# Fused WKV attention and two MLPs on one core: attention grouped by batch instead of by head pair, with the first MLP begun at 256 tokens

**Trace summary.** How to read it: one execution, slowest core, us unless ns; L and a number is a source line. 1 busy time by engine, 2 the same in 40 slices (tenths; PEclk the granted TensorE clock), 3 DMA queues, 4 the chain that set the end, 5 groups by cost and what they waited for, 6 DMA issues and landing times.

```text
span 1175.9 us, 22255 instructions
## 1 busy us (share of the span) xinstructions
PE 1113.1 (95%) x8248; PEld 953.7 (81%) x8248; DVE 673.6 (57%) x1772; ACT 495.1 (42%) x1002; POOL 86.8 (7%) x73
## 2 busy tenths in 40 slices
PE   4778999999999999999999999989999999999996
PEld 4667788878887878788788888878999999999995
DVE  5997777677766776777776522353333333333332
ACT  4554555554454445444544442332333332333321
POOL 2762000000000000000000031121000000000000
PEclk9787999999998999999999999999999999999999
DMA  4531111211111111111110042020201001010100
GB/s 152 165 89 34 36 35 35 64 35 35 40 58 35 40 42 57 39 41 49 60 40 16 1 142 73 28 81 1 54 1 54 1 8 48 1 54 0 27 0 27
DMA packets 61305, 52.73 MB, mean 45 GB/s; under 512 B 27152, under 2 KB 55952, under 8 KB 61200
## 3 DMA queue, kind: packets, MB, share of 16 engines
q1 hardware_dynamic: 61200, 51.32, 14.6%
HBM read 41.88 MB, written 9.44 MB: 44 GB/s over the span
## 4 chain that ended last, share of the span: by engine, by line
PE 78%; DVE 13%; issue 4%; ACT 2%; SPq 1%; DMA 1%; DVEq 0%; ACTq 0%
PE psum L705 22%; PE psum L707 22%; PE psum L706 21%; DVE att L1228 4%; PE psum L647 3%; PE psum L576 3%; PE psum L645 2%; PE psum L567 2%; DVE g_lo L1316 1%; PE psum L653 1%; DVE rd L1198 1%; SPq L379 1%; PE psum L582 1%; DVE kd L1204 1%; ACT rz L878 1%
## 5 line engine op out<-in xcount | busy, mean ns | idle before, releaser
L705 PE MATMUL psum<-x_hi,w_hi 128*128 128x512 f32 x720 | 290.0, 403 | 0.0
L707 PE MATMUL psum<-x_hi,w_lo 128*128 128x512 f32 x720 | 285.6, 397 | 0.0
L706 PE MATMUL psum<-x_lo,w_hi 128*128 128x512 f32 x720 | 285.2, 396 | 0.0
L1379 DVE SCALAR_TENSOR_TENSOR g_full<-psum,g_full 128x512 f32<-128x512 f32 x96 | 66.4, 692 | 186.9 <-ACT g_full L1088 186.9
L1316 DVE TENSOR_TENSOR g_lo<-g_full,g_hi 128x512 fp32r<-128x512 f32 x168 | 124.9, 743 | 80.5 <-ACT g_hi L853 79.8
L853 ACT CAST g_hi<-g_full 128x512 fp32r<-128x512 f32 x168 | 104.4, 622 | 138.4 <-DVE g_full L1379 70.2
L707 PEld LDWEIGHTS psum<-x_hi,w_lo 128*128 128x128 f32 x720 | 136.9, 190 | 30.1
L705 PEld LDWEIGHTS psum<-x_hi,w_hi 128*128 128x128 f32 x720 | 137.7, 191 | 27.7 <-issue 3.4
L706 PEld LDWEIGHTS psum<-x_lo,w_hi 128*128 128x128 f32 x720 | 137.4, 191 | 24.8
L1088 ACT ACTIVATE g_full<-psum 128x512 f32<-128x512 f32 x96 | 57.5, 599 | 199.8 <-PE psum L707 199.8
L705 PE MATMUL psum<-w_hi,g_hi 128*128 128x384 f32 x384 | 130.9, 341 | 7.4 <-DVE g_lo L1316 7.4
(11 more groups left out here) (124 smaller groups left out, 1467.3 us busy)
## 6 DMA issues: line engine op xcount, KB each, us to landing
stage<-in_moe_w_out SPq DMA_DIRECT2D x7, 768.0 KB, 4.6
vt<-in_v SPq DMA_DIRECT2D x48, 96.0 KB
vn<-in_v SPq DMA_DIRECT2D x48, 96.0 KB, 4.5
x_scratch<-x_out SPq DMA_DIRECT2D x18, 256.0 KB, 2.1
x_in<-x_scratch SPq DMA_DIRECT2D x6, 768.0 KB, 4.5
out_y<-o_sb SPq DMA_DIRECT2D x24, 192.0 KB
rt<-in_r SPq DMA_DIRECT2D x44, 96.0 KB
kt<-in_k SPq DMA_DIRECT2D x44, 96.0 KB
```

Source lines behind the costliest of these rows:

```text
L705: mm(o, a_hi, b_hi, start=first, stop=False, skip_group_check=True)
L706: mm(o, a_hi, b_lo, start=False, stop=False, skip_group_check=True)
L707: return mm(o, a_lo, b_hi, start=False, stop=last, skip_group_check=True)
L1379: nc.vector.scalar_tensor_tensor(g_full[:, f % 2, :], psum[:, 4 + f % 4, :], 0.0, g_full[:, f % 2, :], op0=ALU.max, op1=MUL).then_inc(q_re ...
```

**Timings so far.**

- time, median of 3: 1179.68 us (1172.16 to 1179.82)
- span of the profiled execution: 1175.9 us
- TensorE matmul busy: 1113.1 us (95%), 8248 instructions
- VectorE busy: 673.6 us (57%), 1772 instructions
- ScalarE busy: 495.1 us (42%), 1002 instructions
- chain that ended last: PE 78%, DVE 13%, issue 4%, ACT 2%
- DMA packets: 61305, of which 27152 under 512 B
- instructions in all: 22255

**Computes.**

```python
B, H, S, D = 4, 8, 768, 48
for t in range(S):                       # attention, state is B x H x D x D
    cur = einsum('bhd,bhe->bhde', u * k[t], v[t])
    y[t] = einsum('bhd,bhde->bhe', r[t], state + cur)
    state = w[t][..., None] * state + einsum('bhd,bhe->bhde', k[t], v[t])
x = y as (B*S, H*D)                      # 3072 tokens x 384
x = (sigmoid(x @ w_gate) * (x @ w_val)) @ w_out      # d_ff 1536
out = relu(x @ w_in) ** 2 @ w_out2                   # d_ff 2048
```

**Change tried.** An attention group is now one chunk, one batch and all eight heads (24 groups `n`; heads sit as pairs at partitions 0 and 64). The elementwise 4-step blocks are gone: binary levels of 1 to 16 steps (`level`, `keep`, `pairs`) give the weights inside blocks of 32 steps, `choose` puts them together under masks, and a state is kept for every 32 steps (`key_values`, `states_of`, `results`). Groups 0 and 1 run ahead alone; then the first MLP runs in seven passes, the first two of 256 tokens, with groups 2, 3, 4 in the first pass, 5, 6, 7 in the second and four in each of the next four; the last pass has none. The first MLP's weights come in three thirds, nine pieces, six of which are split while the first pass runs. All engines' loops are unrolled. The second MLP's arithmetic is the same. `view` gives an access pattern of a tile; `banks_of` names PSUM banks.

```diff
--- before.py
+++ after.py
@@ sizes @@
-    J = 4
-    NB = C // J
-    G = H // 2
-    NPAIR = 10
-    LEVELS = (2, 3, 4, 5, 6)
-    HALF = C // 2
+    U = H // 2
+    Q = 32
+    NQ = C // Q
...
+    LEVELS = 5
+    GROUPS = NC * B
+    HALF = TOK // 2
+    PASSES = [(0, 0, HALF), (0, HALF, TOK)] + [(c, 0, TOK) for c in range(1, NC)]
+    NPASS = len(PASSES)
+    SLOTS = 3 * F1
+    EARLY = 2
...
@@ groups and weight pieces @@
+        def groups_of(p):
+            if p < 2:
+                return range(EARLY + 3 * p, EARLY + 3 * p + 3)
+            return range(4 * p, min(4 * p + 4, GROUPS))
+        def slot_table(places):
+            table = {}
+            for p in range(NPASS):
+                groups = list(groups_of(p))
+                if not groups:
+                    continue
+                each = SLOTS // len(groups)
+                for i, n in enumerate(groups):
+                    for ninth, name in places:
+                        slot = i * each + ninth * each // 9
...
+        def first_pieces():
+            rows = moe_w_out.rearrange("(f p) n -> p f n", p=P)
+            for third in range(3):
+                cols = slice(third * F1 // 3 * P, (third + 1) * F1 // 3 * P)
+                for part, src in enumerate((moe_w_gate, moe_w_val)):
+                    yield (src.rearrange("(c p) n -> p c n", p=P)[:, :, cols],
+                           w1_hi[:, part, :, cols], w1_lo[:, part, :, cols])
+                fs = slice(third * F1 // 3, (third + 1) * F1 // 3)
+                yield rows[:, fs, :], w2_hi[:, fs, :], w2_lo[:, fs, :]
...
+        def changed(tile, l):
+            h = 1 << l
+            return view(tile, 0, RK_P, h, [[U * C - h, 2], [2 * h, U * C // (2 * h)], [1, h]])
+        def unchanged(tile, l):
+            h = 1 << l
+            return view(tile, 0, RK_P, 0, [[U * C + h, 2], [2 * h, U * C // (2 * h)], [1, h]])
+        def other_half(tile, l):
...
@@ loads (one batch, all heads; before: one head pair, all batches) @@
+            def load_rkw(n):
+                b, c = n % B, n // B
+                for dst, src in zip(rkw_of(n), (r_nat, k_nat, w_nat)):
+                    sp.dma_start(dst[:, :, 0:D], src[b, c]).then_inc(rkw_in[n % 2], 16)
+            def load_vn(n):
+                b, c = n % B, n // B
+                sp.dma_start(vn[:, n % 2, :, :], v_nat[b, c]).then_inc(vn_in[n % 2], 16)
...
@@ TensorE @@
+            def turn_in(n):
+                if n == 0:
+                    pe.wait_ge(clear_ready, 1)
+                pe.wait_ge(rkw_in[n % 2], 3 * 16 * (n // 2 + 1))
+                if n >= 3:
+                    pe.wait_ge(att_ready, n)
+                    pe.wait_ge(kh_ready, n)
+                elif n == 2:
+                    pe.wait_ge(state_ready, 2 * NQ)
+                for x, bank in zip(rkw_of(n), load_banks_of(n)):
+                    for i in range(U):
+                        last = nc.tensor.transpose(psum[:, bank, i * P:(i + 1) * P],
+                                                   view(x, 0, P, i * 2 * HR, [[1, 2 * HR]]), ident[:, :])
+                    if x is rkw_of(n)[1]:
+                        last.then_inc(rk_turned, 1)
+                last.then_inc(w_turned, 1)
+            def pairs(n):
+                b0, b1, b2 = banks_of(n)
+                pe.wait_ge(decay_ready, done_by(n, LEVELS - 1))
+                pe.wait_ge(kept_ready, done_by(n, LEVELS - 1))
+                pe.wait_ge(ru_ready, n + 1)
+                if n >= 2:
+                    pe.wait_ge(state_ready, NQ * n)
+                    pe.wait_ge(xlo_ready, n)
+                for l in range(LEVELS):
+                    h_ = 1 << l
+                    t = level_of(n, l)
+                    for i in range(U):
+                        for q in range(NQ):
+                            for h in range(2):
+                                at = i * C + q * Q
+                                mm(psum[Q * q:Q * q + Q, (b0, b1)[h], l * 64 + i * 16:l * 64 + i * 16 + 16]
+                                   .rearrange("p (n i) -> p n i", i=h_),
+                                   view(t, HR * h, D, U * C + at, [[1, Q]]),
+                                   view(t, HR * h, D, at + h_, [[2 * h_, 16 // h_], [1, h_]]),
+                                   start=True, stop=True)
+                t = level_of(n, 0)
+                for i in range(U):
+                    for q in range(NQ):
+                        for h in range(2):
+                            at = i * C + q * Q
+                            col = LEVELS * 64 + i * Q
+                            last = mm(psum[Q * q:Q * q + Q, (b0, b1)[h], col:col + Q],
+                                      view(t, HR * h, D, U * C + at, [[1, Q]]),
+                                      view(ru_of(n), HR * h, D, at, [[1, Q]]), start=True, stop=True)
+                last.then_inc(pairs_done, 1)
+                t = level_of(n, LEVELS)
+                for i in range(U):
+                    last = nc.tensor.transpose(psum[:, b2, i * P:i * P + RK_P],
+                                               t[0:RK_P, 1, i * C:(i + 1) * C], ident[0:RK_P, 0:RK_P])
+                last.then_inc(keys_turned, 1)
+            def key_values(n, odd):
+                b0, _, b2 = banks_of(n)
+                if not odd:
+                    pe.wait_ge(kh_ready, n + 1)
+                    pe.wait_ge(att_ready, n + 1)
+                    pe.wait_ge(vn_in[n % 2], 16 * (n // 2 + 1))
+                    if n >= EARLY and n + 1 < GROUPS:
+                        pe.wait_ge(rk_ready, n + 2)
+                        pe.wait_ge(total_ready, n + 2)
+                else:
+                    pe.wait_ge(kv_even_done, n + 1)
+                for i in range(U):
+                    for q, bank in ((odd, b2), (2 + odd, b0)):
+                        for h in range(2):
+                            col = odd * U * D + i * D
+                            last = mm(psum[HR * h:HR * h + D, bank, col:col + D],
+                                      kh_of(n)[Q * q:Q * q + Q, 2 * i + h, :],
+                                      vn[Q * q:Q * q + Q, n % 2, 2 * i + h, :], start=True, stop=True)
+                last.then_inc((kv_even_done, kv_odd_done)[odd], 1)
+            def results(n):
+                bank = banks_of(n)[1]
+                pe.wait_ge(state_ready, NQ * n + NQ - 1)
+                t = level_of(n, LEVELS)
+                def from_state(h):
+                    for i in range(U):
+                        for q in range(NQ):
+                            s = carried[HR * h:HR * h + D, n // B % 2, n % B, i * D:(i + 1) * D] if q == 0 else \
+                                states[HR * h:HR * h + D, q - 1, i * D:(i + 1) * D]
+                            col = (2 * i + h) * D
+                            last = mm(psum[Q * q:Q * q + Q, bank, col:col + D],
+                                      view(t, HR * h, D, i * C + q * Q, [[1, Q]]), s,
+                                      start=(h == 0 and i == 0), stop=False, skip_group_check=True)
+                    return last
+                from_state(0).then_inc(half_done, 1)
+                for i in range(U):
+                    for h in range(2):
+                        for q in range(NQ):
+                            col = (2 * i + h) * D
+                            mm(psum[Q * q:Q * q + Q, bank, col:col + D],
+                               att_of(n)[Q * q:Q * q + Q, h * U + i, :], vn[Q * q:Q * q + Q, n % 2, 2 * i + h, :],
+                               start=False, stop=False, skip_group_check=True)
+                pe.wait_ge(half_done, n + 1)
+                from_state(1).then_inc(y_done, 1)
+            def turn_x(n):
+                bank = banks_of(n)[1]
+                pe.wait_ge(y_ready, n + 1)
+                for i in range(KC):
+                    last = nc.tensor.transpose(psum[:, bank, i * P:(i + 1) * P],
+                                               y_nat[:, i * P:(i + 1) * P], ident[:, :])
+                last.then_inc(x_turned, 1)
+            def stay_awake(count):
+                for _ in range(count):
+                    mm(psum[:, GATE, 0:P], ident[:, :], ident[:, :], start=True, stop=True)
+            def three(o, a_hi, a_lo, b_hi, b_lo, first, last):
...
+            def up(p, f, part):
+                c, lo, hi = PASSES[p]
+                F = p * F1 + f
+                if f == 0 and part == 0:
+                    pe.wait_ge(xlo_ready, tokens_ready(p))
+                if p == 0 and f % 4 == 0:
+                    pe.wait_ge(wlo_ready, 3 * (f // 4) + part + 1)
+                if F > 0:
+                    pe.wait_ge((sig_ready, g_ready)[part], F)
+                cols = slice(f * P, (f + 1) * P)
+                for i in range(KC):
+                    last = three(psum[:, GATE + part, 0:hi - lo], w1_hi[:, part, i, cols], w1_lo[:, part, i, cols],
+                                 x_hi[c % 2][:, i, lo:hi], x_lo[c % 2][:, i, lo:hi], i == 0, i == KC - 1)
```

(151 more changed lines are left out.)

1380 lines of the change are left out of this document (435 added, 945 removed).

**Forecast.** TensorE was taken to bound the kernel where the change acts. Start 55, half passes 80, five tiles of 73, 22 groups of 10, stalls 8 and second MLP 428 summed to 1156 us, range 1110 to 1225.

**After the run.** The kernel now needs 11.3% more time.

| | before | after |
|---|---|---|
| time, median | 1179.75 us (4 runs, 1172.16 to 1181.54) | 1312.14 us (4 runs, 1309.9 to 1312.8) |
| span of the profiled execution | 1175.9 us | 1310.9 us |
| TensorE matmul busy | 1113.1 us, 8248 instructions | 1149.5 us, 18604 instructions |
| VectorE busy | 673.6 us | 507.3 us |
| ScalarE busy | 495.1 us | 420.6 us |

The change makes the kernel slower: the ratio after/before is 1.113, with a 95% interval of 1.110 to 1.116. I had forecast 1156 us.

The account below looks back on a forecast made before the run.

Parts of the forecast that it names:

- shorter start: Before the first MLP: two groups as one interleaved chain, not four one after another; 55 us, under half of 106.5.
- no change per group: Attention group on TensorE: pairs 3.4, transposes 2.0, wider matmuls 2.6 us; 8 us, with waits 10 us as before.
- pace of small matmuls: Pair matmuls on TensorE: 18 ns each, from 0.55 us for 31; 192 a group take 3.4 us.
- The half passes: First MLP's two 256-token passes: same number of matmuls at half width, 80 us for 73, plus groups and stalls.
- 8 us of stalls: Half passes: 8 us added because three groups and the weight splits share 80 us on VectorE.
- The four mixed passes: First MLP passes of 512 tokens with four groups: 73 us of MLP each, 10 us a group.
- The rest: Last first-MLP tile, without groups, 73 us, and the second MLP, 428 us.
- strongest way to be wrong: Groups on TensorE: small matmuls don't overlap or instruction fetch can't keep pace; 15 us a group, 1266 us; no separate chance.
- not be the limit: VectorE loses its block work and isn't the limit, save perhaps in the half passes.

**Why the prediction was wrong.**

I forecast 1156 us, from a shorter start and no change in what an attention group costs TensorE. The kernel took 1312 us, where the kernel before took 1180: slower, where I had given 0.58 to faster.

**The step that failed: "no change per group", 10 us.** The pace of small matmuls was read from a stretch of 62 instructions in the kernel before (0.55 us, 18 ns for two) and carried over to a burst of 384 (192 fp32 matmuls, recorded as two instructions each). Inside a burst the pace was right: 216 instructions ran in 2.00 us, 9.3 ns each. But after 119 to 251 of them TensorE stopped for about 2 us, and then went on in pieces of 128 with a gap of about 2 us before each. A group's pairs and key transposes held the engine for 9.1 us, 4.5 of it in such gaps. The old kernel's longest run of small matmuls had 88 instructions and never met this. A mixed pass (a tile of 512 tokens of the first MLP with four attention groups) took 134 us, 15.2 us a group instead of 10.

**What the gaps are.** Cutting each burst into six parts with wide matmuls between them brought 1319 us to 1241. Leaving out half of the pair matmuls brought 1312 to 1175 us. Doubling the columns of 320 of the 384 matmul instructions changed nothing (1310 us), and neither did leaving out seven eighths of the attention's loads from the fifth group on (1308 us). Issuing 64 instructions six times over in the old, rolled kernel brought the same gaps and the piece of 128, and 1392 us. This is a supply of instructions, in blocks of 256 (128 matmuls and their 128 weight loads), one in 3.5 to 4.0 us while a burst lasts (up to 4.6 us in the rolled kernel). The blocks themselves are in the profile: a DMA queue named "instruction" moved 146 packets of 16 KB in the kernel after and 66 before, one for each 256 matmuls and weight loads, and after each gap TensorE went on 2.2 to 3.0 us after such a packet had started. By the Trainium skill, page "Runtime: NRT & Kernel Launch", section "Instruction fetch mechanics", instructions are fetched in blocks of 256, and the fetch is hidden since the engine issues more slowly than it is supplied. The trace agrees with the block of 256 instructions; it doesn't agree that it is hidden, for 98 us of TensorE's idle time between 100 and 800 us are such waits. Why a block takes 2.2 us or more from the start of its packet until TensorE goes on stays open; that the number of data packets doesn't set it was shown.

**The clock.** After a burst with gaps the 512-column matmuls started 0.43 us apart for 2.7 us, and 0.23 to 0.25 us apart afterwards. The granted clock of the mixed passes was 0.90 with the bursts whole and 0.99 with them cut up. This second cost comes and goes with the gaps; I had no term for it. Leaving out half of the pair matmuls puts it at some 28 us, by an estimate: of the 138 us saved, 42 are the time in which these matmuls run and 68 are gaps.

**Where the 155 us between forecast and span lie.** The start was put at 55 us and measured 64: +9. The half passes (the first two passes of the first MLP, of 256 tokens each) with six groups and 8 us of stalls were put at 148 us and took 217: +69. The four mixed passes were put at 452 us and took 535: +83. The rest was 495 us for 501: -6. In the mixed passes that makes 15.2 us a group, which is the 15 us that the prediction gave as its strongest way to be wrong, with 1266 us as the sum. It named there that the engine can't fetch so many unrolled instructions at this pace, and gave that too small a chance. The fetch was right and the unrolling wasn't the point, since the rolled kernel showed the same gaps; the 15 us rested on no row, so that they came out is luck. In the half passes it is (217 - 80)/6 = 22.8 us: they had 36 us of issue waits, 14 us of waits for VectorE where 8 were put, and a granted clock of 0.80. How the rest divides wasn't measured.

**The start.** That the MLP would begin far sooner was right: 64 us instead of 106. But most of it was handed back. The same kernel with the MLP begun at 512 tokens started it at 129 us and took 1323 us; the 65 us at the start were worth 11 at the end. With the bursts cut up in both, the start at 256 tokens was worth nothing (1241 us, and 1237 us at 512 tokens, within the spread of the runs). The granted clock was then 0.83 over the half passes and 0.96 over the first pass of 512 columns; that the width alone makes this difference isn't shown.

**VectorE.** That it would lose work and not be the limit was right: its busy time fell from 674 to 507 us, and TensorE's waits for it in the four mixed passes were 3.5 us.

**The main cause** of the loss against the kernel before is the number of TensorE instructions that a group issues in one burst. TensorE's matmul instructions rose from 8248 to 18604; the gaps account for 98 us and the lower clock after them for more, against 132 us lost in all; and with gaps and clock nearly gone a group still takes 11.6 us of TensorE where it took 10. The 11.6 us were measured with each burst cut into six. With a sixth of the pair matmuls merged away, the bursts cut up and the MLP begun at 512 tokens, the kernel took 1206 us, still 2% over the old one.

**What to carry to other kernels.**

Count TensorE's instructions per burst, weight loads included, as well as its columns: here 240 to 500 were served at full pace, and after that 256 in 3.5 to 4 us. If a burst must be longer, put wide matmuls in between, and look at the granted clock after it. The packets of the profile's "instruction" queue show when the blocks come. A pace read from a short run of instructions may not be carried to one six times as long, and an earlier start is worth only what the passes it feeds can keep.

**What the runs showed of the hardware that I had not expected.**

- Small fp32 matmuls on 32-column tiles ran at one recorded instruction in 9.3 ns, the same for 16 and for 32 columns (2.00 and 2.02 us for 216). By the Trainium skill, page "TensorE: Matmul & The Clock Gate", section "Wait — 56ns, not 53.3ns?", matmuls never start less than about 25 ns apart; the trace disagrees for these matmuls, which go to different tiles in turn: even the two recorded instructions of one fp32 matmul together take 18.6 ns.
- A run of small matmuls between wide ones had its first gap after 119 to 251 matmul instructions, depending on how it met the blocks, and later ones every 128, in rolled and in unrolled code.
- TensorE's instructions came in DMA packets of 16 KB on a queue of their own, one for each 256 of its instructions; in a burst a packet started about when the last matmul of the block before did, and TensorE went on 2.2 to 3.0 us later.
- The granted clock of the mixed passes with the same matmuls went from 0.90 to 0.99 when only their order was changed.
